# ScalarE rounds each chunk of weights one tick sooner, between the two halves of the exps

**Trace summary.** One profiled execution on the slowest core, in us unless ns is written; L12 is line 12 of the kernel. 1 busy time (PEld: TensorE's weight loads), 2 busy tenths in 40 slices (PEclk: granted clock), 3 DMA queues, 4 the chain that ended last, 5 costly groups with the idle time before them and its releaser, 6 DMA issues.

```text
span 661.1 us, 20068 instructions
## 1 busy us (share of the span) xinstructions
PE 612.2 (93%) x8189; PEld 494.5 (75%) x8189; DVE 438.8 (66%) x1248; ACT 275.4 (42%) x913; POOL 138.7 (21%) x297
## 2 busy tenths in 40 slices
PE   4778898799998999999999999999999999999973
PEld 3676787688886888887888888888888988974321
DVE  3778888777776787687776876777685444434223
ACT  5756555354553444434344343454332332230112
POOL 0363241533232314112212122122131000000000
PEclk9998999899998999999999999999999999998997
DMA  8664466593454681454653254652432799685958
GB/s 331 214 203 169 153 195 227 182 342 87 138 183 142 189 263 45 149 169 146 187 190 98 91 180 144 222 182 62 152 114 85 294 431 396 255 334 221 386 208 286
DMA packets 36844, 132.97 MB, mean 201 GB/s; under 512 B 5136, under 2 KB 5136, under 8 KB 35088
## 3 DMA queue, kind: packets, MB, share of 16 engines
q1 hardware_dynamic: 36000, 130.37, 56.4%
q10 hardware_dynamic: 752, 1.31, 0.6%
HBM read 118.55 MB, written 13.11 MB: 199 GB/s over the span
## 4 chain that ended last, share of the span: by engine, by line
PE 76%; DVE 9%; ACT 5%; issue 3%; DMA 3%; SPq 1%; POOL 1%; ACTq 0%; DVEq 0%
PE banks L692 10%; PE banks L714 9%; PE banks L694 9%; PE banks L715 9%; PE banks L716 9%; PE banks L693 9%; PE banks L668 8%; PE banks L636 6%; ACT prob L920 3%; DMA w_sb<-w 2%; PE banks L785 2%; DVE w_lo L1131 1%; DVE other L1049 1%; PE banks L731 1%; DVE own L1032 1%
## 5 line engine op out<-in xcount | busy, mean ns | idle before, releaser
L1310 POOL TENSOR_SCALAR prob<-prob,inv 128x224 f32<-128x224 f32 (+7 forms) x240 | 119.8, 519 | 330.3 <-DVE inv L1080 330.3
L692 PE MATMUL banks<-x_hi,w_hi 128*128 128x384 f32 x384 | 135.6, 353 | 1.0 <-ACT g_a L942 1.0
L694 PE MATMUL banks<-x_hi,w_lo 128*128 128x384 f32 x384 | 130.0, 339 | 0.0
L693 PE MATMUL banks<-x_lo,w_hi 128*128 128x384 f32 x384 | 129.6, 337 | 0.0
L920 ACT ACTIVATE prob<-banks,shift 128x224 f32<-128x224 f32 (+8 forms) x264 | 102.2, 405 | 39.7 <-DVE shift L1054 33.8
L1113 DVE SCALAR_TENSOR_TENSOR g_full<-g_a 128x384 f32<-128x384 f32 x96 | 55.0, 573 | 94.4 <-ACT g_a L942 94.4
L714 PE MATMUL banks<-w_hi,g_hi 128*128 128x512 f32 x288 | 116.8, 406 | 0.0
L716 PE MATMUL banks<-w_hi,g_lo 128*128 128x512 f32 x288 | 113.8, 395 | 0.0
L715 PE MATMUL banks<-w_lo,g_hi 128*128 128x512 f32 x288 | 113.6, 394 | 0.0
L942 ACT ACTIVATE g_a<-banks,small 128x384 f32<-128x384 f32 x96 | 55.9, 582 | 131.6 <-PE banks L694 131.6
L692 PEld LDWEIGHTS banks<-x_hi,w_hi 128*128 128x128 f32 x384 | 72.7, 189 | 9.2 <-issue 4.6
(11 more groups left out here) (117 smaller groups left out, 615.0 us busy)
## 6 DMA issues: line engine op xcount, KB each, us to landing
w_lo<-w_scr SPq DMA_DIRECT2D x40, 512.0 KB, 3.3
w_hi<-w_scr SPq DMA_DIRECT2D x40, 512.0 KB, 4.8
w_sb<-w SPq DMA_DIRECT2D x7, 2048.0 KB, 12.8
qk_sb<-qk SPq DMA_DIRECT2D x32, 384.0 KB, 4.2
w_sb<-w SPq DMA_DIRECT2D x21, 512.0 KB, 9.9
v_sb<-v SPq DMA_DIRECT2D x32, 288.0 KB, 4.5
w_raw<-w_mlp SPq DMA_DIRECT2D x16, 512.0 KB, 6.3
v_sb<-v SPq DMA_DIRECT2D x32, 192.0 KB, 3.5
```

What stands on the lines that cost most here:

```text
L692: pe.matmul(o, wh, xh, start=(c == 0), stop=False)
L693: pe.matmul(o, wh, xl, start=False, stop=False)
L694: mm = pe.matmul(o, wl, xh, start=False, stop=(c == DC - 1))
L1310: pool.tensor_scalar(v_, v_, inv[:, s, hd, n:n + 1], 1.0, ALU.mult, ALU.mult).then_inc(s_norm, 1)
```

**Old kernel.**

- median of 3 runs: 664.11 us (662.53 to 664.24)
- profiled execution: time, span: 662.39 us, 661.1 us
- PE busy: 612.2 us (93%)
- DVE busy: 438.8 us (66%)
- ACT busy: 275.4 us (42%)
- POOL busy: 138.7 us (21%)
- mean granted clock of PE: 0.982
- chain that ended last, by engine: PE 76%, DVE 9%, ACT 5%, issue 3%, DMA 3%

**Reference program.**

```python
# attention: batch 4, 8 heads, 576 positions, head size 64; mask by blocks of 64
scores = np.where(mask, scale * q @ k.T, -1e9)
attn = softmax(scores);  x = (attn @ v) as [2304 tokens, 512]
# first MLP, d_ff 2048
h = x @ w_in
g = np.where(h >= 1, h, np.where(h <= -1, 0.0, (h + 1) ** 2 / 4))
y = g @ w_out
# soft mixture: 8 experts with 4 slots each
logits = y @ phi
slots = softmax(logits, axis=0).T @ y
out = softmax(logits, axis=1) @ (relu(slots @ w1) @ w2)
```

**Modification.** Chunk f is rounded to w_hi by ACT at tick 2f+1 in place of tick 2f+2 (chunks 0 and 1 stay at ticks 3 and 4). The order inside a tick stays. The ticks of DVE's remainders, and of the stores that follow them, stay as they were, and so do POOL's.

```diff
@@ -237,7 +237,8 @@
-        split_w_at = {M0 + 2 * f - 5 if f else M0 - 4: f for f in range(FF)}
+        split_w_at = {M0 + 2 * f - 6 if f > 1 else PRO_PHASES - 1 + f: f for f in range(FF)}
+        split_w_lo_at = {M0 + 2 * f - 5: f for f in range(FF)}
@@ -547,7 +548,7 @@
-            keep_at = {t + 4: f for t, f in split_w_at.items() if f in STREAM}
+            keep_at = {t + 4: f for t, f in split_w_lo_at.items() if f in STREAM}
@@ -1225,8 +1226,8 @@
-                if t in split_w_at and split_w_at[t] >= POOL_SPLITS:
-                    split_w_lo(split_w_at[t])
+                if t in split_w_lo_at and split_w_lo_at[t] >= POOL_SPLITS:
+                    split_w_lo(split_w_lo_at[t])
```

**Predicted.** ScalarE and VectorE were taken to pace TensorE in the first unit, TensorE's own matmuls to bound it afterwards. 2.95 us won less 1.3 us for chunk 15 gave 1.65 us won: 662.4 us, between 659.4 and 666.0.

**Effect.** Run time went down by 0.98%.

The changed kernel takes 657.22 us (median of 5 runs, 654.65 to 657.6), the kernel before 664.11 us (median of 5, 661.52 to 664.24): ratio 0.9902, 95% interval 0.9875 to 0.9929, or 4.7 to 8.3 us faster (6.5 by the ratio, 6.9 by the medians). Timed again on another chip beside 17 runs of the kernel before, the ratio was 0.9919 (0.9903 to 0.9935), 5.4 us.

A forecast was written before the change was run, and what follows sets the result against it.

The forecast's parts named there:

- chunks 5 to 13: First unit, odd chunks: VectorE's wait for the rounding goes; 0.4, 0.7, 1.05, 0.4 and 0.4 us won, 2.95 us.
- Chunk 15: Its load lands near 114.2 us, so g_hi starts late: 1.7 us lost, less 0.4 us of VectorE's wait, 1.3 us.
- g_hi's slip: Where ScalarE's gap is 0.39 us, g_hi and the exps behind it slip by 0.67 us; only 0.4 us won.
- the prediction's own rule: VectorE's wait goes where ScalarE's gap before g_hi holds the 1.06 us rounding; a 0.39 us gap wins only 0.4 us.
- Even chunks: Their roundings go into ScalarE's gaps of 2 us before g_hi and cost nothing.
- That the first unit's gain reaches the end: After the first unit TensorE is bound by its own matmuls, so gains or losses there reach the end nearly whole.

**Why the prediction was wrong.**

The direction was right, though a gain of over 0.3% was given a chance of 0.38 only, and the forecast of 1.65 us was far too small: it said 662.4 us with 659.4 as the lower bound, and the measured time is 657.22 us.

**The main cause of the measured outcome.** ScalarE's rounding of a chunk of weights (w_hi, 1.06 us) left the path from the exps to VectorE's remainder (w_lo, the weights less w_hi) and gate, in the first unit's periods of chunks 5 to 13, where VectorE and ScalarE pace TensorE. A period is the time of four ticks from one attention phase's `shift`, a VectorE instruction that comes once a phase, to the next. In the changed kernel the periods are shorter by 3.66 us for chunks 5 to 13 (4.01 us in a second trace), and VectorE's waits for ScalarE over the first six periods fell from 10.8 to 7.7 us. With those five chunks alone moved the trace won 4.20 us there, and the waits were 7.4 us. With chunk 3 another 1.3 us came, by another mechanism. That makes 5.0 to 5.3 us, and the second timing gave 5.4 us (ratio 0.9919, 0.9903 to 0.9935). The first timing gave 6.5 us with an interval of 4.7 to 8.3, which holds it; the kernel before alone ranged from 658.06 to 664.31 us over the later runs. The shares rest on the traces: timed alone, the five chunks gave 2.3 us (0.7 to 3.8).

**Chunk 15: the step that failed.** The prediction charged 1.3 us for the last chunk ("1.7 us lost, less the 0.4 us that VectorE no longer waits"), whose load comes late, and took that to the end. The loss came, +1.62 us in the period, from a load that took 4.0 us as forecast. But it lay in front of a stop of TensorE that was there anyway: before, TensorE stood 3.60 us in the attention matmuls near 117 us. With ScalarE late, TensorE waited 1.62 us longer first and stood 0.52 us afterwards. With chunk 15 put back to its old place and the others moved, the wait for the exps fell from 2.61 to 0.65 us, the stop was 3.87 us, and the time was the same within the intervals (0.9926 against 0.9919). The stop could be read from the chain of waits before the change ("issue", 3.60 us at 117.45 us), and the prediction's sum passed over it. The end of the stop did not move with chunk 15's rounding: counted from the `shift` ahead of it, TensorE resumed after 9.9 to 10.5 us in the four traces with chunk 15 in its old place and the stores in theirs, and after 10.0 to 10.6 us in the three with chunk 15 moved. With the stores asked for later it was 8.3 us.

**Chunk 3: the term that was left out.** The prediction counted only the chunks whose remainder is VectorE's, and gave no reason for leaving the others at nothing. Chunk 3's remainder is GpSimd's; rounded sooner, it starts 2.1 us sooner, and no longer runs beside VectorE's gate and sums: `rest`, four small VectorE instructions of the sums, fell from 1.69 to 0.75 us. Moved alone, chunk 3 shortened the first period by 1.31 us and the time by 1.5 us (ratio 0.9977, 0.9957 to 0.9997). The Trainium skill, in "SBUF — State Buffer", section "SBUF: two separate sides", says that a GpSimd instruction that reads SBUF and a VectorE instruction with two SBUF inputs take one pair of ports in turns, and that whoever comes second stands still. The trace agrees so far as it goes, since `rest` reads `rsum` twice and was 2.3 times as long beside GpSimd; the ports themselves are not seen in it.

**Chunks 5 to 13: the mechanism right, the size too small.** The prediction gave 0.4, 0.7, 1.05, 0.4 and 0.4 us, by VectorE's wait where the idle gap before g_hi (the rounding copy of the gate) holds the rounding, and less where it does not: 2.95 us. The periods showed 0.38, 1.11, 1.18, 0.51 and 0.48 us, 3.66 in all. In the three other traces with these chunks moved the sum was 4.0 to 4.2 us, for there chunk 5 gave 0.87 us and not the 0.4 that were left after g_hi's slip. Chunk 7's gap was 1.05 us for a wait of 1.04 us, so that its 0.7 was too low by the prediction's own rule. Before the change:

```profile
64.17 0.53 ACT L949 ACTIVATE g_hi<-g_full 128x384 fp32r<-128x384 f32 x1 [1.05 <-DVE g_full L1116]
67.52 1.29 DVE L1131 TENSOR_TENSOR w_lo<-w_raw,w_hi 128x512 fp32r<-128x512 f32 x2 [1.04 <-ACT w_hi L936]
```

The three add up: the forecast's 1.65 us, 1.3 of chunk 15, 1.3 of chunk 3 and 0.7 to 1.25 of chunks 5 to 13 make 5.0 to 5.5 us.

**Even chunks: right.** They were to cost nothing, in gaps of 2 us. With the odd chunks and chunk 3 alone the periods reach 4.2 and 1.3 us, as much as with all of them.

**That the first unit's gain reaches the end: right, with scatter.** The lead of 5.9 us at 144 us was 5.8 us at 494 us and 5.0 us at the end of the span. In single traces it moved by more: in the second trace of the changed kernel from 7.1 to 8.3 us between these places, with the five chunks alone from 4.5 to 3.4 us.

**What TensorE waited for.** Its next instructions: in all eight traces the stop ended 1.3 to 1.5 us after a packet of 16 KB on the queue q8 of kind "instruction" had landed, and that packet started about when the stores of the split weights left the DMA engines free (118.75 to 119.71 us before, with the matmuls at 121.04 us). The Trainium skill, in "Runtime: NRT & Kernel Launch", section "Instruction fetch mechanics", says that an engine's sequencer fetches its next block of instructions through a DMA queue of its own. The traces agree with that, by the packet; that the stores delay it is inferred from their times, and from the stop of 1.68 us in place of 3.60 when the stores were asked for later.

**What stays open.** With chunk 15 alone moved, the kernel was timed 1.6 us faster (0.9976, 0.9958 to 0.9994), and no trace shows where. With later stores the stop was 1.9 us shorter, and the time showed no difference (0.9992, 0.9964 to 1.0019).

**What to carry to other kernels.**

An instruction that another engine waits for, standing behind work of its own engine, is often best put into that engine's own idle time ahead of it: look for the idle time and its releaser first, and price each place by the smaller of gap and wait. Price also what the finished product lets the third engine do sooner, and what that no longer collides with. And before a loss is taken to the end, see what the engine that sets the pace does right after it: a loss ahead of a stop that ends by something else, here the landing of TensorE's next instructions, is free up to the length of the stop.

**What the hardware showed beside that.**

After TensorE's idle times near 115 us the granted clock fell to half (1.2 GHz) in seven of the eight traces, but for very different times. With chunk 15 put back, after 0.65 and 3.87 us of idle time, it was 0.50 for over 6 us; in the second trace of the changed kernel, after 2.63 and 1.68 us, it did not fall at all. Stretches of 2 us of the two (TensorE's busy time is the second number, the granted clock the third from the end):

```profile
116.00:118.00 2.00, 2.00 (x10) 1.94 (x9) 1.47 (x6) 0.33 (x1) 1.71 (x6) 0.50 0.19 41
118.00:120.00 2.00, 2.00 (x8) 2.00 (x7) 0.00 (x0) 0.00 (x0) 1.86 (x14) 0.50 0.94 269
120.00:122.00 2.00, 2.00 (x7) 1.61 (x6) 0.99 (x2) 1.64 (x7) 2.00 (x12) 0.50 0.21 83
```

```profile
116.00:118.00 2.00, 2.00 (x13) 2.00 (x12) 1.90 (x7) 0.14 (x1) 2.00 (x6) 1.00 0.42 108
118.00:120.00 2.00, 2.00 (x11) 1.61 (x10) 1.90 (x6) 1.81 (x7) 1.57 (x5) 1.00 0.96 285
```

TensorE was busy throughout in both. With chunk 15 put back the lead over the kernel before fell by 1.62 us in the period with those 6 us at half clock. Such stretches are a part of the scatter of several microseconds between executions of one kernel, and a single trace's lead after them is not to be taken for the change's.
